# Even and odd weight blocks dealt to different steps of an expert tile, h in two shifted halves, x kept twice

## The diff under test

Step p used to take the blocks 2p and 2p+1. Now steps 0 and 1 take the four even blocks, steps 2 and 3 the four odd ones. x is written twice by each of the two instructions that make it, the second copy 2560 bytes behind the first, and steps 2 and 3 read the second. h is in two halves 4608 bytes apart, steps 0 and 1 in the first, steps 2 and 3 in the second. Some small tiles are used as pads, `plan_rows` and `xr` move into memory of `kv_store`, and the matmuls that fill waits in the attention's opening get other addresses and shapes.

By the sizes of the tiles, from the start of a weight block to the start of what streams through it, modulo 1024 bytes: before, 448 for even blocks and -64 for odd ones; after, -64 for all. The attention's second product has -64 before and after.

```diff
-        sb("pad_weights", [P, 16])
+        gates = [None, sb("gates2", [P, 2 * E + P])]
...
-        x_hi = sb("x_hi", [P, 2, BLOCK], F32R)
-        x_lo = sb("x_lo", [P, 2, BLOCK], F32R)
-        h_hi = sb("h_hi", [P, HP, 2 * BLOCK], F32R)
-        h_lo = sb("h_lo", [P, HP, 2 * BLOCK], F32R)
+        oT = sb("oT", [P, 2, BLOCK])
+        rows = sb("rows", [P, 2, GSUB, LG + LINE])
+        h_hi = sb("h_hi", [P, 2, HP * BLOCK + P], F32R)
+        h_lo = sb("h_lo", [P, 2, HP * BLOCK + P], F32R)
+        x_split = sb("x_split", [P, 2, 2, 5 * P], F32R)
...
+        def chunk(p, m):
+            return 4 * (p % 2) + 2 * m + p // 2
+        def x_copies(c, low):
+            return x_split[:, c % 2, :, low * BLOCK:(low + 1) * BLOCK]
+        def x_for(c, low, p):
+            return x_copies(c, low)[:, p // 2, :]
+        def h_of(h, p):
+            return h[:, p // 2, p % 2 * 2 * BLOCK:(p % 2 + 1) * 2 * BLOCK]
...
-                            f = slice((2 * p + m) * P, (2 * p + m + 1) * P)
-                            for k, (hl, x) in enumerate(((0, x_hi), (0, x_lo), (1, x_hi))):
+                            f = slice(chunk(p, m) * P, (chunk(p, m) + 1) * P)
+                            for k, (hl, low) in enumerate(((0, 0), (0, 1), (1, 0))):
                                 ins = nc.tensor.matmul(bank[p][:, m * BLOCK:(m + 1) * BLOCK], layer.w1[c % 2][:, hl, f],
-                                                       x[:, c % 2, :], start=k == 0, stop=k == 2)
+                                                       x_for(c, low, p), start=k == 0, stop=k == 2)
...
-                                ins = nc.tensor.matmul(bank[4][:, 0:BLOCK], layer.w2[c % 2][:, hl, 2 * p + m, :],
-                                                       h[:, p, t], start=p == m == k == 0,
+                                ins = nc.tensor.matmul(bank[4][:, 0:BLOCK], layer.w2[c % 2][:, hl, chunk(p, m), :],
+                                                       h_of(h, p)[:, t], start=p == m == k == 0,
...
-                        nc.scalar.activation(x_hi[:, c % 2, :], bank[5][:, 0:BLOCK], ACT.Copy).then_inc(x_hi_done, 1)
+                        nc.scalar.activation(x_copies(c, 0), bcast_mid(bank[5][:, 0:BLOCK], 2), ACT.Copy).then_inc(x_hi_done, 1)
...
-                        nc.vector.tensor_tensor(x_lo[:, c % 2, :], bank[5][:, 0:BLOCK],
-                                                x_hi[:, c % 2, :].bitcast(F32), ALU.subtract).then_inc(x_lo_done, 1)
+                        nc.vector.tensor_tensor(x_copies(c, 1), bcast_mid(bank[5][:, 0:BLOCK], 2),
+                                                x_copies(c, 0).bitcast(F32), ALU.subtract).then_inc(x_lo_done, 1)
```

More of the change, by code:

```diff
@@ L139, in moe_kernel @@
                for t in (kv_hi, kv_lo)]]
-        sb("pad_q", [P, 16])
+        gates[0] = sb("gates1", [P, E + P])
+        sums = sb("sums", [P, 4, SUB])
         q_hi = sb("q_hi", [P, 2, BLOCK], F32R)
         q_lo = sb("q_lo", [P, 2, BLOCK], F32R)
-        sb("pad_moving", [P, 96])
+        sb("pad_moving", [P, 224])
         pT_hi = sb("pT_hi", [P, PAIRS, 2 * BLOCK], F32R)
         pT_lo = sb("pT_lo", [P, PAIRS, 2 * BLOCK], F32R)
-        x_hi = sb("x_hi", [P, 2, BLOCK], F32R)
-        x_lo = sb("x_lo", [P, 2, BLOCK], F32R)
-        h_hi = sb("h_hi", [P, HP, 2 * BLOCK], F32R)
-        h_lo = sb("h_lo", [P, HP, 2 * BLOCK], F32R)
+        oT = sb("oT", [P, 2, BLOCK])
[3 more added lines that the diff above has]
+        x_split = sb("x_split", [P, 2, 2, 5 * P], F32R)
         w_raw = sb("w_raw", [P, 2, FF])
@@ L154, in moe_kernel @@
         probs = sb("probs", [P, 2, SUB, NKEY])
-        oT = sb("oT", [P, 2, BLOCK])
-        rows = sb("rows", [P, 2, GSUB, LG + LINE])
         before = sb("before", [P, P], BF16)
@@ L173, in moe_kernel @@
         id_step = sb("id_step", [P, GSUB], I32)
-        gates = [sb("gates1", [P, E + P]), sb("gates2", [P, 2 * E + P])]
         key_of = sb("key_of", [P, STRIPE // POOL, WW // RUN])
         neg_max = sb("neg_max", [P, 2, SUB])
-        sums = sb("sums", [P, 4, SUB])
         den = sb("den", [P, 2, GSUB])
@@ L221, in moe_kernel @@
         tile_plan = sb("tile_plan", [P, 2, 3])
-        plan_rows = [sb(f"plan_row{n}", [1, 3, P], I32) for n in range(2)]
-        xr = sb("xr", [P, 4, SUB, PITCH])
+        plan_rows = [kv_store[0:1, at:at + 3 * P].bitcast(I32).rearrange("p (a t) -> p a t", a=3) for at in (3 * FF, 3 * FF + 3 * P)]
+        xr = kv_store[:, 2 * GSUB * (LG + LINE):][:, 0:4 * SUB * PITCH].rearrange("p (k s c) -> p k s c", k=4, s=SUB)
         psum = ctx.enter_context(nc.psum_tensor("psum", [P, 8, 512], F32))
@@ L1094, in warm_split, with warm_score @@
                                          line[:, 2 * BLOCK + moving:2 * BLOCK + moving + n], start=True, stop=True)
+                def warm_score(count, weights, moving):
+                    line = pT_hi[:, :, :].rearrange("p j t -> p (j t)")
+                    keys = line[:, 2 * BLOCK + moving:2 * BLOCK + moving + 6 * P].rearrange("p (k a c) -> p k a c", k=3, a=2)
+                    for _ in range(count):
+                        nc.tensor.matmul(bank[3][:, 0:SPLIT], line[:, weights:weights + P], keys[:, :, 0, :],
+                                         start=True, stop=True)
                 def pool_keys(n, ps, first=False):
@@ L1208, in lead @@
                     warm_split(6, 16, 0, BLOCK)
-                    warm_split(6, 64, 0, BLOCK)
+                    warm_split(6, 144, 0, BLOCK)
                     pe.wait_ge(key_of_done, 1)
@@ L1230, in lead @@
                         elif n < KC - 2:
-                            warm_split((7, 7, 7, 4)[n], (24, 32, 48, 16)[n], 0, BLOCK if n < 3 else 2 * BLOCK)
+                            warm_score(5, (16, 144, 0, 64)[n], 16 if n == 2 else 0)
                         else:
-                            warm_split(4, 16, 0, SPLIT)
+                            warm_score(4, 128, 0)
                     pe.wait_ge(kv_lo_done, KC)
@@ L1498, in h_high @@
                         wait(act, down_done, i, HP * UNROLL, HP * (c - 1) + p + 1)
-                        nc.scalar.activation(h_hi[:, p, :], bank[p][:, :], ACT.Relu).then_inc(h_hi_done, 1)
+                        nc.scalar.activation(h_of(h_hi, p), bank[p][:, :], ACT.Relu).then_inc(h_hi_done, 1)
                 def yT_out(i, c):
@@ L1544, in _ @@
             def _(dve):
-                nc.vector.memset(pT_hi[:, :, :].rearrange("p j t -> p (j t)")[:, 0:4 * BLOCK + 16].bitcast(F32), 1.0).then_inc(warm_in, 1)
+                nc.vector.memset(pT_hi[:, :, :].rearrange("p j t -> p (j t)")[:, 0:5 * BLOCK + 16].bitcast(F32), 1.0).then_inc(warm_in, 1)
                 dve.wait_ge(ident_done, 1)
@@ L1707, in h_low @@
                         wait(dve, h_hi_done, i, HP * UNROLL, HP * c + p + 1)
-                        nc.vector.scalar_tensor_tensor(h_lo[:, p, :], bank[p][:, :], 0.0, h_hi[:, p, :].bitcast(F32),
+                        nc.vector.scalar_tensor_tensor(h_of(h_lo, p), bank[p][:, :], 0.0, h_of(h_hi, p).bitcast(F32),
                                                        ALU.max, ALU.subtract).then_inc(h_lo_done, 1)
```

## The computation

```python
kv_flat = kv_pool.reshape(B, -1, C) @ w_sr           # 4x4 mean pooling first
s = (q @ kv_flat.transpose(0, 2, 1)) / np.sqrt(C)    # B 2, 12288 queries, 768 keys, C 128
x = softmax(s) @ kv_flat
for layer in (moe, moe2):                            # E 8 experts, D 128, F 1024
    e = argmax(x @ w_gate)
    ye = np.maximum(x[mask] @ w1[e], 0.0) @ w2[e]
    x[mask] = gate_w[mask, None] * ye                # moe2: times a sigmoid output gate too
```

## Where the time went without the edit

| what | value |
| --- | --- |
| time, median of 3 (lowest to highest) | 1908.79 us (1908.16 to 1913.32) |
| the profiled execution | 1906.55 us, span 1904.7 us |
| TensorE busy | 1881.3 us, 99% of the span |
| VectorE, ScalarE, GpSimd busy | 69%, 57%, 39% |
| granted TensorE clock | 0.999 of full speed |
| `up` and `down` matmuls | 9,600, each 128x256 |

### Its profile

The page is one execution under the profiler, slowest core; times in us unless marked ns, Lnnn a source line. Parts: engine busy times, 40 slices in busy tenths (PEclk is TensorE's granted clock), DMA queues, the critical chain, the costliest instruction groups (busy, mean ns, idle before and its releaser), DMA issues. The chain is left out here.

```text
span 1904.7 us, 53868 instructions
## 1 busy us (share of the span) xinstructions
PE 1881.3 (99%) x16010; PEld 1861.3 (98%) x16010; DVE 1317.5 (69%) x3525; ACT 1078.6 (57%) x2333; POOL 738.9 (39%) x821
## 2 busy tenths in 40 slices
PE   8999999999999999999999999999999999999998
PEld 7999999999999999999999999999999999999998
DVE  6777787778878677767667676766555555555555
ACT  4677777777777544445445454444555554545544
POOL 5466653456663323322322332334333333333333
PEclk9999999999999999999999999999999999999999
DMA  8345532155541421111241111151211114231111
GB/s 322 105 156 175 185 128 78 52 183 186 177 158 59 138 74 57 53 47 53 96 135 51 53 53 47 57 186 54 56 45 45 45 45 170 88 127 45 45 43 34
DMA packets 138042, 185.90 MB, mean 98 GB/s; under 512 B 17426, under 2 KB 95381, under 8 KB 134369
## 3 DMA queue, kind: packets, MB, share of 16 engines
q1 hardware_dynamic: 112640, 134.16, 22.2%
q0 software_dynamic: 25312, 50.65, 7.5%
HBM read 98.41 MB, written 87.63 MB: 98 GB/s over the span
## 5 line engine op out<-in xcount | busy, mean ns | idle before, releaser
L1708 DVE SCALAR_TENSOR_TENSOR h_lo<-psum,h_hi 128x512 fp32r<-128x512 f32 x800 | 553.4, 692 | 415.7 <-ACT h_hi L1499 409.8
L1499 ACT ACTIVATE h_hi<-psum 128x512 fp32r<-128x512 f32 x800 | 478.8, 598 | 602.5 <-PE psum L1293 598.5
L406 POOL DMA_INDIRECT y_bucket<-kv_store,place x200 | 194.4, 972 | 449.9 <-DVE place L372 400.1
L1293 PE MATMUL psum<-x_hi,w 128*128 128x256 f32 x1600 | 365.8, 293 | 2.2 <-DMA w<-w_table 2.0
L1293 PE MATMUL psum<-x_hi,w_split 128*128 128x256 f32 x1600 | 362.6, 290 | 4.3 <-DMA w_split<-w_table 3.0
L988 POOL DMA_INDIRECT out<-rows x200 | 193.9, 969 | 396.0 <-DVE rows L1728 358.1
L1310 PE MATMUL psum<-h_hi,w 128*128 128x256 f32 x1600 | 341.8, 278 | 0.0
L406 POOL DMA_INDIRECT x_bucket<-rows,place x192 | 190.0, 990 | 291.9 <-DVE place L372 213.3
L1293 PEld LDWEIGHTS psum<-x_hi,w_split 128*128 128x128 f32 x1600 | 273.2, 189 | 5.1 <-issue 4.9
L1293 PEld LDWEIGHTS psum<-x_hi,w 128*128 128x128 f32 x1600 | 272.4, 188 | 2.8 <-issue 1.7
L1310 PEld LDWEIGHTS psum<-h_hi,w 128*128 128x128 f32 x1600 | 271.4, 188 | 0.0
(11 more groups left out here) (175 smaller groups left out, 4193.8 us busy)
## 6 DMA issues: line engine op xcount, KB each, us to landing
w_table<-w_split SPq DMA_DIRECT2D x64, 512.0 KB, 3.7
w_raw<-in_moe_w SPq DMA_DIRECT2D x64, 256.0 KB, 4.6
xr<-x_bucket SPq DMA_DIRECT2D x100, 132.0 KB, 2.5
xr<-y_bucket SPq DMA_DIRECT2D x100, 132.0 KB, 2.7
kv_store<-in_kv SPq DMA_DIRECT2D x24, 512.0 KB, 11.7
q_in<-in_q SPq DMA_DIRECT2D x48, 256.0 KB, 2.8
w<-w_table SPq DMA_DIRECT2D x12, 1024.0 KB, 5.8
w_split<-w_table SPq DMA_DIRECT2D x8, 1024.0 KB, 6.4
```

Source lines behind the costliest of these rows:

```text
L406: nc.gpsimd.indirect_dma_start(r.bucket[:, :], bass.IndirectOffsetOnAxis(r.place[:, g, s:s + 1], 0), r.rows[:, g, s, LG:], None, bounds_ch ...
L1293: ins = nc.tensor.matmul(bank[p][:, m * BLOCK:(m + 1) * BLOCK], layer.w1[c % 2][:, hl, f], x[:, c % 2, :], start=k == 0, stop=k == 2)
L1499: nc.scalar.activation(h_hi[:, p, :], bank[p][:, :], ACT.Relu).then_inc(h_hi_done, 1)
L1708: nc.vector.scalar_tensor_tensor(h_lo[:, p, :], bank[p][:, :], 0.0, h_hi[:, p, :].bitcast(F32), ALU.max, ALU.subtract).then_inc(h_lo_done, 1)
```

## A guess before measuring

The prediction took TensorE as the limit in the expert layers, hardly ever idle. It summed 1908.8 + 33 (waits on the x chain) - 7 (distance gain) to about 1934 us, 8 in 10 between 1885 and 1955.

## On the chip

The kernel now needs 0.91% more time.

The kernel after the change takes 1925.32 us (median of 8 runs, 1924.57 to 1927.30), the kernel before 1908.17 us beside it. The ratio is 1.0091, 95% interval 1.0080 to 1.0103: 17 us slower. The profiled executions span 1925.2 and 1904.7 us.

What follows compares the result with a forecast made beforehand.

Steps and rivals of the forecast that it cites:

- this chain: PSUM to x_hi to x_lo to the next tile's first up matmul: growth 0.49 us against 0.36 us slack.
- a new wait of 0.13 to 0.2 us: TensorE before each tile's first up matmul, once a tile: 26 to 40 us over 200 tiles.
- the new distance between weights and moving data: Expert-layer matmuls, all at -64 bytes: at most 1 to 2 ns gained on some 48 per tile, 0 to 15 us.
- The strongest way to a faster kernel: 448 bytes costs 6 ns per matmul: 43 us lost against 26 us wait, near 1892 us; faster by over 0.3%: 0.33.
- the h halves, the order of the blocks and the moved tiles cost nothing: Layout parts of the change, claimed to add no time to the kernel.
- 33 us of waits less 7 of gain: The forecast's sum: 1908.8 + 33 - 7, about 1934 us.

## Looking back

### Why the prediction was right, and where its sizes were off

The main cause of the loss is that x is written twice by the two instructions that every tile's first `up` matmul waits for. Taken out of the changed kernel it gives the loss back: with x written once the kernel took 1905.8 us against 1925.3 after the change and 1908 before; with both copies kept but the second made later, off that chain, 1904.4 us. Put alone into the kernel before it makes 1921.4 us, 13.3 of the 17.2 us. The waits can be counted: ahead of the first `up` matmuls the gaps between matmul starts sum to 14.0 us before the change and 34.2 us after it, 20.2 us more. What lies between these figures is the pace of the matmuls, which moved by some 60 ns a tile, up in one layer and down in the other; its cause is open (last section).

- The prediction named this chain, with a slack of 0.36 us against a growth of 0.49 us, and a new wait of 0.13 to 0.2 us in each tile. In the second layer that is what came: the mean gap rose from 65 to 226 ns, by 0.16 us a tile.
- The step that was mis-sized is the count of the tiles that wait. A row of the second layer was taken for all 200 tiles, 26 to 40 us. In the first layer the gap rose only from 60 to 99 ns, 0.04 us a tile, and in two of four tiles not at all. The slack was larger there. By the median for each place in the loop of four, the kernel before had the low part of x ready 0.52, 0.60, 0.52 and 0.69 us ahead of the first `up` in the first layer, and 0.35 to 0.43 us in the second. This is one tile of its first layer, with 795.85 - (794.90 + 0.42) = 0.53 us:

```profile
794.90 0.42 DVE L1702 TENSOR_TENSOR x_lo<-psum,x_hi 128x256 fp32r<-128x256 f32 x1
...
795.45 0.66 PE L1325 MATMUL psum<-gates,oT 128*128 128x144 f32 x4
...
795.85 0.38 PE L1293 MATMUL psum<-x_hi,w 128*128 128x256 f32 x1
```

  The reason is that four matmuls with 144 columns fill the place that two transposes have in the second layer. The changed kernel in the first layer:

```profile
796.82 0.22 ACT L399 ACTIVATE expd<-below 128x32 f32<-128x32 f32 x1
...
796.94 0.59 ACT L1516 ACTIVATE x_split<-psum 128x512 fp32r<-128x512 f32 x1
...
797.56 0.69 DVE L1725 TENSOR_TENSOR x_split<-psum,x_split 128x512 fp32r<-128x512 f32 x1 [0.17 <-ACT x_split L1516]
...
797.87 0.65 PE L1348 MATMUL psum<-gates,oT 128*128 128x144 f32 x4
...
798.38 0.97 PE L1316 MATMUL psum<-x_split,w 128*128 128x256 f32 x6
```

  Their starts and the first `up` lie 0.51 us apart, 0.12 of it wait, so the place itself takes about 0.39 us against 0.14 in the second layer. That room hides most of the chain's growth of 0.48 us; the two tiles of four that still wait are those whose x is made behind a small exponential on ScalarE, as here. The mean over both layers is 0.10 us a tile, 20 us in all, where the prediction had 33.
- The prediction gave the new distance between weights and moving data 7 us of gain, at most 15, from a comparison of 0.79 with 0.78 us. No run shows such a gain: with the distance turned round for every `up` and `down` matmul (448 bytes in place of -64) the kernel took 1927.2 us against 1925.3, with overlapping intervals, so at most some 2 us for all of them. The Trainium skill says in "TensorE: Matmul & The Clock Gate", section "Step-by-step: what each phase is for", that the weights come through a read port of their own and take no read bandwidth from the running matmul; the two times agree with that for the two distances tried.
- The strongest way to a faster kernel, a cost of several ns at 448 bytes that the groups after a transpose hide, is refuted by the same run: six matmuls take about 680 or 707 ns with either distance.
- That the h halves, the order of the blocks and the moved tiles cost nothing held in the sum only: with x written once and all of them kept, the ratio to the kernel before is 0.9989 (0.9980 to 0.9999), but thirty matmuls of a tile took 30 ns more in the first layer and 37 less in the second.
- The sum was 33 us of waits less 7 of gain. Two errors leaned opposite ways, a wait that was 13 us too large and a gain of 7 us that did not come. The forecast was 1934 us, the time 1925; that it lies within 9 us owes something to this.

### What to carry to other kernels

Before an instruction on a dependency chain is made wider, measure the slack of the chain at its end, in every stage that uses it: half of the tiles here had about a quarter of a microsecond more than the others. If a second copy is needed, make the first one alone, let the consumer go on it, and make the second after the next urgent work; here that was worth 21 us although it adds instructions. A wait shorter than the modelled tail of a matmul does not show as idle time of TensorE: compare starts, or the busy time of the weight loads.

### What the runs showed of the hardware that was not expected

Matmuls of 256 float32r columns run at two paces, about 113.5 ns (six in 681 ns) and about 117.9 ns (six in 707), at a granted clock of 1.00 in both. A pace holds over many matmuls, changes mostly where other matmuls or a wait interrupt the row, and often comes back at the same place in the loop of four tiles. This table, worked out from the starts in one profiled execution of each kernel, counts for each place in the loop the tiles out of 24 (tiles 4 to 99 of a layer) whose sixth group of six is fast:

```
                                            layer 1           layer 2
kernel before                              1  24   0  24     6   4   4  20
kernel before, x written twice            16  23   2  24     5  21  21  24
after the change (-64 bytes)              14   1   4   1    12  21  23  21
the same with 448 bytes throughout        13   1   3   1     9  20  21  23
the change, x written once                23   2  20   1     3  23  23  24
the change, second copies made later      23   2  20   1     2  24  24  24
```

The third and fourth kernel differ in the distance alone and have nearly the same pattern, so the distance does not choose the pace. Nor is the longer wait ahead of the first `up` needed for the faster pace of the second layer: the last two kernels have it with gaps of 28 ns. In the first layer the second and fourth tile of four are fast in both kernels with the old layout and slow in all four with the new one. The changed kernel loses 56 ns a tile to its pace in the first layer and gains 59 in the second. All five kernels that are fast in the second layer have the tile `xr` in memory of `kv_store`, where the kernel before has not, but no run changed that alone. What chooses the pace was not found out.

The Trainium skill, "TensorE: Matmul & The Clock Gate", section "Wait — 56ns, not 53.3ns?", gives N / 2.4 GHz + 2.5 ns between starts for back-to-back matmuls at full clock. For 256 columns that would be 109.2 ns, an estimate from that page; both paces measured here, 113.5 and 117.9 ns, are slower, so for these float32r matmuls, each with a weight load of its own, the measurement decides.
